# Token weights transposed by the host and split on ACT and POOL, with the first angles inside the MLP loop

**Trace summary.** One profiled execution on the slowest core, in us unless ns is written; L12 is line 12 of the kernel. 1 busy time (PEld: TensorE's weight loads), 2 busy tenths in 40 slices (PEclk: granted clock), 3 DMA queues, 4 the chain that ended last, 5 costly groups with the idle time before them and its releaser, 6 DMA issues.

```text
span 779.5 us, 11008 instructions
## 1 busy us (share of the span) xinstructions
PE 732.8 (94%) x3826; PEld 615.4 (79%) x3826; DVE 438.5 (56%) x755; ACT 333.8 (43%) x693; POOL 298.7 (38%) x274
## 2 busy tenths in 40 slices
PE   3999999999998996899999999999977999999998
PEld 2788988988887775788888888888865787888876
DVE  2999999999999556623221121211146657754533
ACT  2889989988888334233101111101114333322201
POOL 3788887788784257545000000200002124312100
PEclk9999999999999997999999999999998999999999
DMA  6366644334320104322000003100012220000002
GB/s 170 96 151 149 165 103 117 95 90 116 76 72 15 42 1 135 89 74 68 1 0 1 1 1 98 51 1 0 1 55 77 62 92 27 1 14 27 14 28 81
DMA packets 48135, 47.86 MB, mean 61 GB/s; under 512 B 15828, under 2 KB 35924, under 8 KB 48084
## 3 DMA queue, kind: packets, MB, share of 16 engines
q1 hardware_dynamic: 44244, 41.65, 19.8%
q0 software_dynamic: 3840, 5.53, 2.7%
HBM read 30.26 MB, written 3.15 MB: 43 GB/s over the span
## 4 chain that ended last, share of the span: by engine, by line
PE 71%; DVE 16%; issue 5%; POOL 2%; ACT 2%; DMA 2%; SPq 1%; POOLq 0%; ACTq 0%; DVEq 0%
PE PS L908 19%; PE PS L910 19%; PE PS L909 19%; DVE negmax L1259 6%; DVE ETL L1269 4%; DVE affine L1262 2%; PE PS L999 2%; PE PS L1039 2%; PE PS L1025 2%; PE PS L1024 2%; PE PS L1040 2%; PE PS L1137 1%; PE PS L1144 1%; ACT OS L811 1%; ACT E L799 1%
## 5 line engine op out<-in xcount | busy, mean ns | idle before, releaser
L1369 DVE SCALAR_TENSOR_TENSOR HL<-PS,HH 128x512 fp32r<-128x512 f32 x48 | 33.1, 690 | 176.5 <-ACT HH L869 176.5
L869 ACT ACTIVATE HH<-PS 128x512 fp32r<-128x512 f32 x48 | 28.7, 598 | 200.2 <-PE PS L910 200.2
L799 ACT ACTIVATE E<-PS,affine 128x768 f32<-128x768 f32 x96 | 95.2, 991 | 38.3 <-DVE affine L1262 36.1
L1259 DVE TENSOR_REDUCE negmax<-PS 128x1 f32<-128x768 f32 x96 | 90.8, 945 | 16.7 <-PE PS L1025 15.5
L1269 DVE TENSOR_TENSOR ETL<-PS,ETH 128x384 fp32r<-128x384 f32 x192 | 97.1, 545 | 2.8 <-ACT ETH L792 2.8
L999 PE MATMUL PS<-ident,E 128*128 128x128 f32 x576 | 81.5, 275 | 2.3 <-DVE ETL L1269 2.3
L792 ACT ACTIVATE ETH<-PS 128x384 fp32r<-128x384 f32 x192 | 82.5, 484 | 0.9 <-PE PS L999 0.8
L908 PE MATMUL PS<-W2H,HH 128*128 128x512 f32 x192 | 75.3, 392 | 2.4 <-DVE HL L1369 2.4
L1039 PE MATMUL PS<-ETH,VHL 128*128 128x384 f32 x192 | 72.4, 377 | 5.2 <-ACT OS L811 4.6
L908 PE MATMUL PS<-UTH,W 128*128 128x512 f32 x192 | 75.8, 395 | 0.2 <-issue 0.2
L910 PE MATMUL PS<-W2H,HL 128*128 128x512 f32 x192 | 75.3, 392 | 0.0
(11 more groups left out here) (175 smaller groups left out, 1536.6 us busy)
## 6 DMA issues: line engine op xcount, KB each, us to landing
RAW<-in_moe_w_ch_dram SPq DMA_DIRECT2D x32, 256.0 KB, 2.7
QK<-in_qk_dram SPq DMA_DIRECT2D x16, 384.0 KB, 3.9
QM<-TOPH SPq DMA_DIRECT2D x16, 192.0 KB, 2.9
KM<-TOPL SPq DMA_DIRECT2D x16, 192.0 KB, 3.2
VR<-in_v_dram SPq DMA_DIRECT2D x16, 192.0 KB, 2.7
TOPL<-QM SPq DMA_DIRECT2D x16, 192.0 KB, 2.7
TOPH<-TOPH SPq DMA_DIRECT2D x16, 192.0 KB, 3.0
out_dram<-fin SPq DMA_DIRECT2D x12, 256.0 KB, 2.0
```

The source lines that it names most:

```text
L799: nc.scalar.activation(E[:, tile % NE, :], s_bank(tile)[:, 0:S], ACT.Exp, bias=affine[:, t, 1:2], scale=affine[:, t, 0:1], accum_out=esum[ ...
L1259: nc.vector.tensor_reduce(negmax[:, t, 1:2], s_bank(tile)[:, 0:S], AX_X, ALU.max, negate=True).then_inc(s_max, 1)
```

**Old kernel.**

| what | us |
|---|---|
| median of 3 runs (lowest to highest) | 782.68 (780.46 to 783.19) |
| the profiled execution, time | 781.82 |
| the profiled execution, span | 779.5 |
| PE busy, share of the span | 732.8 (94%) |
| DVE busy | 438.5 (56%) |
| ACT busy | 333.8 (43%) |
| POOL busy | 298.7 (38%) |
| mean granted TensorE clock | 0.987 |

**Computes.**

```python
def _moe_ref(x, w_ch1, w_ch2):
    X = np.fft.fft(x, axis=1)
    X = np.fft.fft(X, axis=2)
    mixed = np.real(X).astype(np.float32)
    u = x + mixed
    mu = np.mean(u, axis=-1, keepdims=True)
    var = np.mean((u - mu) ** 2, axis=-1, keepdims=True)
    un = (u - mu) / np.sqrt(var + 1e-06)
    ch = np.maximum(un @ w_ch1, 0.0) @ w_ch2
    return (u + ch).astype(np.float32)

def _moe2_ref(x, w_theta, w_tok_r, w_tok_i, w_ch):
    theta = x @ w_theta
    cos_t, sin_t = (np.cos(theta), np.sin(theta))
    zr = x * cos_t
    zi = x * sin_t
    yr = np.einsum('ts,bsd->btd', w_tok_r, zr)
    yi = np.einsum('ts,bsd->btd', w_tok_i, zi)
    y = yr + yi
    u = x + y
    return (u + np.maximum(u @ w_ch, 0.0)).astype(np.float32)

def reference(**kwargs):
    ...
    attn_out = _attn_ref(**attn_kwargs)
    B, H, S, D = attn_out.shape
    x = np.ascontiguousarray(attn_out.transpose(0, 2, 1, 3)).reshape(B, S, H * D)
    x = _moe_ref(x=x, **moe_kwargs)
    return _moe2_ref(x=x, **moe2_kwargs)
```

**Patch.** The host hands over the token weights already transposed. They are loaded by rows into three source buffers, in one list: the angle weights' 4 blocks, the token weights' 12, the channel weights' 4; ACT copies each to its high part (`load` steps) and POOL subtracts. The `weights` steps, and the staging buffers with the loads from POOL's queue, are gone. The token weights' buffers are one per row block and lie over blocks of W1 and W2 that the MLP's last chunk has already used, so the first loads, angles and Z values stand beside MLP steps 33 to 46 (`ONSET`). The first tile's six `mix` products go by output banks 4, 5, 0, 1, 2, 3, and the addition of the last MLP chunk stands right behind the loop. Ahead of the loop the order of POOL's updates, weight splits and row scales and of ACT's weight copies is another, and DVE does two row moments and two normalizations inside the loop.

```diff
+ONSET = {33: [("load", 0, 0)], 34: [("load", 1, 0)], 35: [("load", 2, 0)], 36: [("load", 3, 0)],
+         38: [("rows", 0, 0)], 39: [("rows", 1, 0)], 40: [("theta", 0, 0)], 41: [("reduce", 0, 0)],
+         42: [("theta", 1, 0), ("sines", 0, 0)], 43: [("reduce", 1, 0)], 44: [("sines", 1, 0), ("load", 4, 0), ("load", 5, 0)],
+         45: [("z", 0, 0)], 46: [("load", 6, 0), ("load", 7, 0)]}
 ORDER = (0, 3, 1, 4, 2, 5, 6, 9, 7, 10, 8, 11)
 NRAW, EARLY = 5, 2
 CIRCLE = 25
 LEAD = 8
 FIRST = LEAD + 2
-SCALES = (LEAD + 1, FIRST + 10, FIRST + 14, FIRST + 18)
+SCALES = tuple(FIRST + 8 + 4 * i for i in range(4))
...
-    WTH = put("WTH", [P, 2, QT, S], F32R, region)
-    WTL = put("WTL", [P, 2, QT, S], F32R)
-    ZH = put("ZH", [P, NZ, 2, DM], F32R)
-    ZL = put("ZL", [P, NZ, 2, DM], F32R)
-    WCH = put("WCH", [P, DT, DM], F32R)
-    WCL = put("WCL", [P, DT, DM], F32R)
-    XTH = put("XTH", [P, 2, DT, P], F32R)
+    XTH = put("XTH", [P, 2, DT, P], F32R, region)
     XTL = put("XTL", [P, 2, DT, P], F32R)
     TK = put("TK", [P, 2, DM])
     TR = put("TR", [P, 2, DM])
     SC = put("SC", [P, 2, 2, DM])
-    assert used[0] <= ut_at
+    ZF = put("ZF", [P, 2, 2, DM])
+    w2l_at = dft_at + 4 * FT * DM
+    ZH = put("ZH", [P, NZ, 2, DM], F32R, dft_at + 4 * 2 * DM)
+    ZL = put("ZL", [P, NZ, 2, DM], F32R, w2l_at + 4 * EARLY * DM)
+    WTH, WTL = [], []
+    pair = 4 * 2 * S
+    for c, at in enumerate((region + 8 * 4096, region + 11 * 4096, region + 14 * 4096, dft_at + 4 * 8 * DM, w2l_at + 4 * 8 * DM)):
+        WTH.append(put(f"WTH{c}", [P, 2, S], F32R, at))
+        WTL.append(put(f"WTL{c}", [P, 2, S], F32R, at + pair))
+    WTH.append(put(f"WTH{QT - 1}", [P, 2, S], F32R, dft_at + 4 * 14 * DM))
+    WTL.append(put(f"WTL{QT - 1}", [P, 2, S], F32R, w2l_at + 4 * 14 * DM))
     half_ut = 4 * DT * CH * P
-    ZF = put("ZF", [P, 2, 2, DM], F32, ut_at)
-
+    WCH = put("WCH", [P, DT, DM], F32R, ut_at)
     WAH = put("WAH", [P, DT, DM], F32R, ut_at + half_ut)
...
-        chunks = []
-        for name, w, hi, lo in (("wth", wth, WAH, WAL), ("wch", wch, WCH, WCL)):
-            for c in range(DT):
-                chunks.append((name, P, DM, w[c * P:(c + 1) * P, :], hi[:, c, :], lo[:, c, :]))
-        n_wth, n_wch = DT, 2 * DT
+        last_weights = [(wth[c * P:(c + 1) * P, :], WAH[:, c, :], WAL[:, c, :]) for c in range(DT)]
+        for c in range(QT):
+            for j, w in enumerate((wti, wtr)):
+                last_weights.append((w[c * P:(c + 1) * P, :], WTH[c][:, j, :], WTL[c][:, j, :]))
+        last_weights += [(wch[c * P:(c + 1) * P, :], WCH[:, c, :], WCL[:, c, :]) for c in range(DT)]
+        n_wth, n_wch = DT, len(last_weights)
+
+        def source_of(n):
+            return SRC[:, n % NSRC, 0:last_weights[n][0].shape[1]]
...
-        def weights(*ks):
-            return [("weights", k, 0) for k in ks if k < 4 * QT]
-
-        steps += [("rows", 0, 0), ("rows", 1, 0), ("theta", 0, 0), ("reduce", 0, 0)] + weights(0) + [("sines", 0, 0)] + weights(1, 2, 3)
-        steps += [("z", 0, 0), ("theta", 1, 0), ("reduce", 1, 0)] + weights(4) + [("sines", 1, 0)] + weights(5)
+        for g in sorted(ONSET):
+            steps += ONSET[g]
+        n_onset = len(steps)
...
-            for t in range(QT):
-                if m == 0:
-                    beside[t] += weights(QT + t)
-                elif t not in (0, 2):
-                    beside[t] = weights(4 * n + (1, 3, 4, 5).index(t)) + beside[t]
+            if m < 4:
+                beside[1] += [("load", 8 + 2 * m + i, 0) for i in range(2)]
+            elif m == 4:
+                beside[1] += [("load", k, 0) for k in range(16, n_wch)]
             if m >= QT:
                 beside[1] += [("again", m - QT, 0)]
                 beside[4] += [("channel", m - QT, 0)]
-            for t in range(QT):
+            for i, t in enumerate((4, 5, 0, 1, 2, 3) if m == 0 else range(QT)):
                 steps.append(("mix", m, t))
                 if m % QT == QT - 1:
                     steps.append(("add", m - QT + 1 + t, t))
-                steps += beside[t]
+                steps += beside[i]
...
-            for i in range(2 * QT):
-                if i >= 2:
-                    sp.wait_ge(s_w, 2 * (i - 1))
-                w, cols = (wtr if i % 2 else wti), slice((i // 2) * P, (i // 2 + 1) * P)
-                sp.dma_start(nat[:, i % 2], w[:, cols].rearrange("(t p) n -> p t n", p=P)).then_inc(s_nat[i % 2], 16)
-                if n < n_wth:
-                    stage_chunk(n)
-                    n += 1
-                    stage_chunk(n)
-                    n += 1
-            while n < n_wch:
-                stage_chunk(n)
-                n += 1
+            for n, (src, _, _) in enumerate(last_weights):
+                if n >= NSRC:
+                    sp.wait_ge(s_wlow, n - NSRC + 1)
+                sp.dma_start(source_of(n), src).then_inc(s_src[n % NSRC], 16)
...
             update(0, 0)
+            update(0, 1)
+            low(0)
             row_scale(0)
-            update(0, 1)
+            low(1)
             row_scale(1)
-            low(0)
-            low(1)
+            low(2)
             update(0, 2)
-            for n in range(2, len(pieces)):
+            for n in range(3, len(pieces)):
                 low(n)
                 if n in SCALES:
                     row_scale(2 + SCALES.index(n))
-            pool.wait_ge(s_h, FT * (NCH - 1))
-            load_high("wth")
-            split_low(n_wth)
-            pool.wait_ge(s_hused, FT * NCH)
-            load_high("wch")
+
+            def weight_low(n):
+                pool.wait_ge(s_whigh, n + 1)
+                _, high, low_part = last_weights[n]
+                nc.gpsimd.tensor_tensor(low_part, source_of(n), high.bitcast(F32), ALU.subtract).then_inc(s_wlow, 1)
+
+            for n in range(n_wth + 2):
+                weight_low(n)
             for n in range(NT):
                 for j in range(2):
                     pool.wait_ge(s_sin, 2 * n + 1 + j)
                     if n >= 2:
                         pool.wait_ge(s_zl, 2 * (n - 2) + 1 + j)
                     nc.gpsimd.tensor_tensor(ZF[:, n % 2, j], X[:, n, :], SC[:, n % 2, j], ALU.mult).then_inc(s_zf, 1)
-                if n >= 3:
-                    split_low(n_wch, 1)
+                for k in range(n_wth + 2 + 2 * n, min(n_wth + 4 + 2 * n, n_wch)):
+                    weight_low(k)
...
             for g in range(TG):
                 half_high(1, g)
-                high(2 + g)
-            high(7)
+                if g < HALF:
+                    high(2 + g)
 
             def norm_high(n):
                 c, j = divmod(n, CH)
@@ -851,13 +827,44 @@
             norm_high(0)
             norm_high(1)
             sine_part(1, 0)
+            high(5)
             sine_part(1, 1)
             norm_high(2)
             norm_high(3)
             sine_part(1, 2)
             edge_part(1)
+            high(6)
+            high(7)
             high(LEAD)
...
+                elif kind == "load":
+                    act.wait_ge(s_src[n % NSRC], 16 * (n // NSRC + 1))
+                    nc.scalar.activation(last_weights[n][1], source_of(n), ACT.Copy).then_inc(s_whigh, 1)
...
+                    for name in ONSET.get(g, ()):
+                        step(*name)
+            act.wait_ge(s_hused, FT * NCH)
+            for name in steps[n_onset:]:
+                step(*name)
...
-                    pe.wait_ge(s_wl, 4 * (c + 1) if n < QT else 4 * QT)
+                    pe.wait_ge(s_wlow, n_wth + 2 * (c + 1))
                     if n == 0:
-                        pe.wait_ge(s_x2, NT)
+                        pe.wait_ge(*((s_x2, CH * (NCH - 1) + t + 1) if t < CH else (s_hl, FT * NCH)))
                     if n == QT:
                         pe.wait_ge(s_u2, t + 1)
                     ts = slice(t * P, (t + 1) * P)
                     for j in range(2):
-                        last = product(PS[:, t, :], WTH[:, j, c, ts], ZH[:, n % NZ, j], WTL[:, j, c, ts], ZL[:, n % NZ, j],
+                        last = product(PS[:, t, :], WTH[c][:, j, ts], ZH[:, n % NZ, j], WTL[c][:, j, ts], ZL[:, n % NZ, j],
...
+            for g in range(FT * NCH):
+                c, f = divmod(g, FT)
+                if c + 1 < NCH and f in NEXT:
+                    norm_transpose(CH * (c + 1) + NEXT.index(f))
+                hidden(g)
+                if g:
+                    shrink(g - 1)
+                for name in ONSET.get(g, ()):
+                    step(*name)
+            shrink(FT * NCH - 1)
+            for name in steps[n_onset:]:
+                step(*name)
...
+                    elif c == 0 and f == HALF:
+                        row_moments(4)
+                        row_moments(5)
+                    elif c == 0 and f <= HALF + QT:
+                        row_moments(QT + f - HALF - 1)
+                        if f == QT:
+                            normalize(4)
+                            normalize(5)
```

(113 more changed lines are left out.)

6 lines of the change are left out of this document (removed).

**After the run.** Run time went down by 4.8%.

The changed kernel takes 744.13 us (median of 4 runs, 743.83 to 744.51), against 782.19 us for the kernel before in the same comparison: a ratio of 0.9516, 95% interval 0.9497 to 0.9534, or 38 us less. The forecast was 757.7 us, with a range of 749 to 766 us; the kernel is faster than that. The profiled execution took 744.5 us, its span is 742.7 us, 36.8 us under the span of before.

What follows compares the result with a forecast made beforehand. Latency bounds the stretch before the first token product, TensorE what follows; 13 + 6 + 4 + 3 = 26 us off 782.7, less 1 us for new joints, gives 757.7 us, 8 times in 10 between 749 and 766.

Steps and rivals of the forecast that it cites:

- The stretch between the loop and the first token product: From the MLP's last product to the first token product, 19.5 us, latency-bound: 6.6 us of work moves into the loop, about 13 go.
- 18 groups of transposes at 0.33 us, 6 us: Behind 595.26 us, where TensorE is the bound: 18 groups of weight transposes disappear, 0.33 us each, 6 us in sum.
- 4 us of waits behind the first token product: Waits that go with a 3.8 us weight load holding POOL's queue and smaller gaps before 610 us: 4 us saved.
- 1 us of new waits in the loop: In the MLP loop: new joints from the work moved there cost 1 us, taken off the 26 us gain.
- The rival: ACT or POOL waits in the loop, holding up late MLP steps; first token product no earlier: 796 us, no chance given.
- 3 of the 5.7 us of idle time ahead of the loop: Ahead of the MLP loop: reordering POOL's first weight split and ACT's weight copies saves 3 us of 5.7 idle, ended at 296.97.

**Why the prediction was right in kind and wrong in size.**

The forecast was 25 us less, from four gains and one loss; it became 38 us less. The main cause of the faster time as a whole is that TensorE, the bound of the last 450 us, lost its waits and its transposes of weights: its 19.5 us between the MLP's last product and the first token product went to nothing. The main cause of the miss is the order of small work ahead of the MLP loop, which was forecast at 3 us and is worth 12 us. With that order alone put back the kernel took 756.5 us instead of 744.1 us, and with it alone made new in the kernel before 770.4 us instead of 782.4 us. Of the 13.6 us between forecast and time this term makes 9, the charge of 1 us for new waits in the loop another, and the transposes behind the first token product and the waits there, each put a little too low, 1.4; some 2 us are not placed.

- *The stretch between the loop and the first token product is bound by latency; of its 19.5 us 6.6 us are work that moves, and 13 us go.* Right. The loop took in the work with TensorE busy without a break from 320 to 570 us, and the first token product follows 0.22 us behind the last MLP product. With the first angles, and two token weight loads with them, back behind the loop, the kernel took 760.2 us, 16.1 us more. The stretch was then 16.5 us long without any transposes of weights: 6.6 us of work and 9.9 us of its own chain of waits, so some 3 us of the 19.5 belonged to the weights. 5.8 us more came behind the first token product (a granted clock of 0.64 in the first token products, and a second wait of 2.16 us for the third tile); how much of these the late angles and how much the late weights cost isn't shown.
- *18 groups of transposes at 0.33 us, 6 us.* Right: 54 transposes put into the changed kernel cost 6.6 us, 0.36 us a group. No engine has to transpose what the host can lay out. The Trainium skill, "TensorE: Matmul & The Clock Gate", Part 4, gives about 275 ns for a bf16 transpose of 128 by 128 in a kernel's context; the trace agrees for float32 (272 ns each for the 54), but matmuls overlap, and the price in time is 0.12 us for each.
- *4 us of waits behind the first token product.* Right: the stretch lost 11.4 us, the 6.6 us of transposes leave 4.8 us, and 4.0 of these are waits of TensorE (5.0 us before, 1.0 after).
- *1 us of new waits in the loop.* There were none. The rival was that ACT or POOL, each in its own program order, would wait in the loop for a load or for Z and hold up the late MLP steps, up to 796 us. ACT does wait for POOL's product before step 46 (1.42 and 0.61 us), but the hidden values of a step are needed a whole step later, and TensorE never waited. The rival was also priced too high: 0.5 us on 48 steps is 24 us and not 25, and the new work stands beside steps 33 to 46 only.
- *3 of the 5.7 us of idle time ahead of the loop.* This is the step that failed, in two ways. First, I took half of the idle time off where all of it went, and about 2 us more: only two waits of 0.52 and 0.75 us are left ahead of the loop, and the matmuls behind the old gap had run at a granted clock of 0.50, at 1.2 GHz, four transposes in 1.09 us where eight now take as long. The loop starts 7.8 to 8.0 us earlier. Second, I stopped at the loop's start and never looked at its first steps. There, in the kernel before, the first shrink product waited 2.44 us, and the clock was 0.50 from 316 to 319 us, behind the wait; that is another 4.2 us. Both stood in the trace of before.

How the 12 us come about: two chains, each through an engine that works in program order and stands before something not yet needed. The first goes through ACT: it waited 9 us for a weight of the MLP, because POOL freed that weight's buffer only behind two updates and two row scales, and the finished half transform was copied behind that wait. Either POOL's new order or ACT's new order takes this wait away: with POOL's alone put back 747.1 us, with ACT's alone 746.3 us, with both 752.8 us, 8.6 us more where the single prices add up to 5.2 us. With POOL's alone put back the price isn't a long wait but the clock, 0.50 from about 291 to 298 us behind a wait of only 0.79 us. The second goes through DVE: it waited in front of two normalizations for POOL's row scale, ahead of splitting the first hidden values. With that put back alone the kernel took 751.7 us, with TensorE waiting 4.89 us and a clock of 0.58 for 4 us; with the row scale two weight splits earlier the wait was 2.43 us and the time 748.4 us, so the place of that scale is shown to make 3.3 of the 7.6 us. The Trainium skill, "Perfetto Trace Analysis", Tensor Engine Instruction (MATMUL, LD_WEIGHTS), says that the queues of ACT, DVE and GpSimd are strictly first in, first out; the rows agree: in the kernel with both orders put back ACT copied the half transform only at 295.58 us, right behind a weight that it had waited 9.10 us for, and with POOL's order alone put back, where that weight comes later in ACT's order, at 287.63 us.

The three parts of this order cost 3.0, 2.2 and 7.6 us when put back one by one, 12.8 us in sum, and 12.4 us together. That these are so near is chance: two of them cover for each other (8.6 instead of 5.2), and the third is cheaper when the loop starts late (a wait of 2.46 us instead of 4.89).

What stays open: the comparison by medians gives 38.1 us and the two profiled spans 36.8 us. The two profiled executions themselves took 781.8 and 744.5 us, 37.3 us apart, each within its kernel's spread; the rest was not looked into.

**What to carry to other kernels.**

Where several engines run in program order, look for instructions that wait for something not needed yet, with a ready one behind them: POOL's busy share is about 40% of the span, but it was busy with weight splits just then, and the row scale of under 1 us behind them held TensorE up for 4.9 us in one of these kernels. Follow the change through to the first steps of the stage behind it, and count a wait of TensorE with the slow matmuls that come with it. Read the granted clock where no long wait stands too. Put one part back at a time, and pairs as well: two cures for one wait each look cheap when they are taken away alone.

**What the runs showed of the hardware.**

- The granted clock falls around waits of TensorE, but the length of the wait beside it doesn't say whether it will. In the kernel before it fell to 0.50 (1.2 GHz) at 292 us, inside the wait of 5.70 us that ended at 296.97 us, and came back at 302 us. Behind a wait of 4.89 us it was 0.58 for 4 us. Around the wait of 5.94 us before the first token product it was 0.50 from 577 to 583 us. With POOL's order alone put back it was 0.50 from about 291 to 298 us with TensorE busy, behind a wait of only 0.79 us.
- A wait of 2.4 us had both outcomes. In the kernel before and in the one with the old order the clock fell behind it (0.76 in the stretch of 7 us around it, and 0.61 over 4 us). In the profiled execution of the kernel whose row scale was moved it stayed at 1.00, though three more executions of that kernel have a mean clock of 0.997 or 0.998. Why isn't shown.
- The sines inside the loop cost one table load on ACT in all, though ACT goes back and forth between them and Relu: 1283 ns at 535.3 us, with the first sine starting directly behind it at 536.6 us. The Trainium skill, "ScalarE: Activation LUTs", What ACT_TABLE_LOAD costs, has the same 1283 ns and adds a drain of 1380 ns; the trace agrees with the first and shows nothing of the second.
- POOL subtracts a weight block of 128x768 in 1.8 us while ACT copies one in 0.8 us (pairs of 3.64 and 1.57 us). Splitting the token weights there instead of on DVE added 24 us to POOL's busy time, and no wait of TensorE from 288 us on ends with POOL. What the kernel would take with these splits on DVE wasn't measured.
